# A three-stage kernel of linear attention, SoLU block and mixture of experts: the start reordered around chunk 0's levels, and the first tiles of experts 0 and 1 moved behind the last ranks

## The chip, the core and the metric

The kernel runs on one core of one Trainium2 chip. Its time is device time in microseconds (us) from launch to end. The core has a matmul engine (TensorE, PE in the profile; PEld is its weight load), VectorE (DVE), ScalarE (ACT), GpSimd (POOL) and SyncE (SP), each with its own in-order program; they meet only at semaphores. SyncE, ScalarE and GpSimd issue the DMAs here.

## What is computed

```python
# 1. attention: B, H, S, D = 4, 8, 768, 48
for t in range(S):
    cur = einsum('bhd,bhe->bhde', u * k[t], v[t])
    y[t] = einsum('bhd,bhde->bhe', r[t], state + cur)
    state = w[t][..., None] * state + einsum('bhd,bhe->bhde', k[t], v[t])
x = y.transpose(0, 2, 1, 3).reshape(3072, 384)

# 2. SoLU block: w_in 384 x 1024, w_out 1024 x 384
h = x @ w_in
solu = h * softmax(h)
x = (layernorm(solu) * g_ln) @ w_out

# 3. mixture of experts: 8 experts, top 1, w1[e] 384 x 1024, w2[e] 1024 x 384
logits = x @ w_gate
e = argmax(logits);  gate = softmax(logits)[e]
out = gate * (relu(x @ w1[e]) @ w2[e])
```

All inputs and outputs are float32.

## The kernel before

**Chunks.** The sequence is cut into NG = 12 chunks of 64 steps; a chunk gives two tiles of 128 tokens, numbered m = 2c and 2c + 1. Within a chunk the recurrence is done by six levels (`levels`, `decay`, `scores`, `pyramid`): TensorE multiplies r and k lanes, VectorE multiplies them by the decay and merges the products by mask into A; each level waits for the one before (`lev_done`, `decayed`, `lev_copied`). The diagonal of A (the bonus u) is computed on VectorE (`product_k`, `product_u`, `bonus`, 768 columns each) and spread by GpSimd (`diagonal`). For chunk 0 the diagonal goes into A[1] and `diagonal_merged` copies it into A[0].

**The order by hand.** The loop `for g in range(NG + 2)` is written out for each engine: iteration g works on the levels of chunk g, the outputs and state of chunk g - 1 (`outputs`, `k_transposed`, `kv`, `state_scale`, `state_add`), the first tiles of the SoLU block (`x_transposed`, `up`, `hmax`, `exp`, `solu`, `square`, `norm_transposed`, `down`), and the routing of chunk g - 2 (`route1`, `rank`, `route2`, `scatter`). What an engine waits for, everything behind it in its list waits for too. GpSimd's list in iteration g is `diagonal(g + 1)`, `spread(2g - 2)`, `scatter(g - 2)`, `spread(2g - 1)`. `spread` gives the scale with which ScalarE's `x2_copy` takes a SoLU tile out of PM[1], and `k_transposed(g)` writes its second half into PM[1] behind `x2_copy(2g - 2)`.

**Weights made in iterations 0 and 1.** w_in is split into a high and a low float32r part (`win_high` on ScalarE, four `win_low` on VectorE, semaphore `win_split`); SyncE loads chunk 1 into the same buffer behind `win_split` 4. w_out is scaled by g_ln, its column means are taken on TensorE (`column_means`, four parts) and subtracted (`centre`), it is transposed (`wc_transposed`) and multiplied with w_gate (`logit_weights`, 3 times 8 matmuls of 8 columns), and split (`wout_high`, `wout_low`, `logits_high`, `logits_low`). `warm` is a number of matmuls of ones whose result nobody reads.

**Routing.** Each token is written by an indirect DMA (`scatter`) to row e * CAP + rank of the DRAM tensor xs, with rank counted through all chunks. At the end the counts are known: each expert's rows are padded to 128 by a DMA (`pad_rows`, 4 on SyncE and 4 on ScalarE, with `pads_out`), and VectorE computes a table TAB of up to 31 tiles (row, expert, weight slot), semaphore `table_ready`.

**Expert tiles.** Tile j: load its 128 rows (XS), transpose (`rows_t`), split into high and low (`rows_high` on ScalarE, `rows_low` on GpSimd), 18 matmuls (`up2`), relu, 8 transposes (`relu_t`), split (`relu_high`, `relu_low`), 24 matmuls (`down2`), gate, indirect DMA to the output. Tiles 0 to 2 are written out, 3 to 30 are a loop. Weights of expert e are loaded raw by SyncE (`weights(e)`) and split by VectorE (`split`) into slot e % 2, once the tiles of expert e - 2 are through.

Of the kernel before, what the change touches and what calls it, by code (L numbers as in the profile page):

```python
# [6 lines left out]
E, F, DM = 8, 1024, H * D  # L7
# [31 lines left out]
def build(nc, rkw, rk_rows, v, u_rows, w_in, g_ln, w_out, w_gate, w1, w2, out):  # L39
# [8 lines left out]
    with ctx:  # L48
# [3 lines left out]
        def sem(name):  # L52
# [18 lines left out]
                for n in range(2)]  # L71
# [4 lines left out]
        WCT = [HE, EX, HE]  # L76
# [28 lines left out]
        CNT, NTL, END, ROWC, SLOTW = (sb(n, [P, E]) for n in ("CNT", "NTL", "END", "ROWC", "SLOTW"))  # L105
        IDQ = [sb(f"IDQ{q}", [P, 1], i32) for q in range(4)]
# [11 lines left out]
        PADROW = A[0][:, :, :].rearrange("p x t -> p (x t)")[:, 0:XW]  # L118
        XS = [RKW[q // 2][:, q % 2, 0:XW] for q in range(4)]
        XST, HRT = XT[0], LNT  # L120
# [19 lines left out]
                 "rank_done", "rank_copied", "counted", "pj_ready", "pair_counted", "pos_summed", "pos_ready", "id_ready",  # L140
                 "cnt_done", "padrow_ready", "pad_tile_out", "padpos_ready", "pads_out", "tab_step", "table_ready",
# [8 lines left out]
        xs_in = [sem(f"xs_in{q}") for q in range(4)]  # L150
        out_written = [sem(f"out_written{q}") for q in range(4)]
# [44 lines left out]
        def _(sp):  # L196
# [47 lines left out]
            load_v(1)  # L244
            sp.wait_ge(s["c0_ready"], 1)
# [26 lines left out]

            pad_rows(sp, range(E // 2))
            sp.wait_ge(s["xst_done"], 1)
# [7 lines left out]
        def _(pool):  # L282
# [55 lines left out]
            def scatter(c):  # L338

                for i in range(2):  # L340
# [4 lines left out]
                    pool.wait_ge(s["gate_ready"], c + 1)  # L345
                    pool.wait_ge(s["pos_ready"], c + 1)
# [4 lines left out]

            for l in range(LV):
                mask(l)
# [15 lines left out]
            for ap, pat, base in ((K128[:, :], [[P, NT]], 0), (JIO[:, :], [[1, JX]], 0), (J128[:, :], [[P, JX]], 0),  # L369
# [45 lines left out]
            def rows_low(j):  # L415

                pool.wait_ge(s["xst_high"], j * 2 + 2)
                nc.gpsimd.tensor_tensor(XST[1][:, 0:DM], XFULL, XST[0][:, 0:DM].bitcast(f32),  # L418
                                        ALU.subtract).then_inc(s["xst_split"], 1)

            def relu_low(j):

                for k in range(2):
                    a = slice(512 * k, 512 * k + 512)
                    pool.wait_ge(s["hrt_high"], j * 4 + (2 * k + 2))
                    nc.gpsimd.tensor_tensor(HRT[1][:, a], HFULL[:, a], HRT[0][:, a].bitcast(f32), ALU.subtract).then_inc(s["hrt_split"], 1)  # L426

            pool.wait_ge(s["table_ready"], 1)
            first_rows = [row_of(j) for j in range(4)]
            pool.wait_ge(s["pad_tile_out"], 16)  # L430
            pool.wait_ge(s["pads_out"], 16 * E)
            for p in range(2):
                pool.wait_ge(scattered[p], 32 * len(range(p, NT // 2, 2)))
# [974 lines left out]
```

## Time and profile before

| | |
|---|---|
| median of 3 runs | 784.62 us (781.97 to 785.85) |
| the profiled execution | 782.55 us, span 781.0 us |
| TensorE busy | 732.8 us, 94% of the span |
| VectorE busy | 467.2 us, 60% |
| ScalarE, GpSimd busy | 302.4 us, 300.0 us |
| mean granted TensorE clock | 0.979 of full speed |

The span runs from the first to the last instruction; the time of the execution is 1.55 us longer. A row of the timeline gives the start, the time taken, the engine, the line of the kernel, the operation, what it writes and reads, and in brackets the engine's idle time before it and what ended that. "issue" means that the profile shows nothing that it waited for. A float32 matmul is recorded as two instructions. PEclk of 1.00 is 2.4 GHz, 0.50 is 1.2 GHz.

### The profile page before, as it was taken

The numbers are of one execution on the slowest core, as the hardware profiler recorded it, in microseconds if no ns is written. First come the engines' busy times: TensorE is split into PE (matmuls) and PEld (weight loads), VectorE is DVE, ScalarE is ACT, GpSimd is POOL, SyncE is SP. The second block draws the span as 40 slices with busy tenths as digits, with TensorE's granted clock in tenths as the row PEclk, the third lists the DMA queues.
The fourth block names the chain that finished last, engine by engine and source line by source line (L and its number), as shares of the span: only waits on it lengthen the run. The fifth ranks groups of instructions, "written<-read, shape, count | busy, mean of one in ns | idle before, by whom it ended". The sixth has DMA issues, their size and how long they took to land.

```text
span 781.0 us, 25279 instructions
## 1 busy us (share of the span) xinstructions
PE 732.8 (94%) x10148; PEld 637.5 (82%) x10149; DVE 467.2 (60%) x866; ACT 302.4 (39%) x575; POOL 300.0 (38%) x369
## 2 busy tenths in 40 slices
PE   7899999999999999999998769999999999999993
PEld 4587898888888888888887627999999999999993
DVE  5877888888889888887874660564346264400000
ACT  4242343333333334333444304444444444444441
POOL 3400122213222142521404123666566556655552
PEclk9799999999999999999999989999999999999998
DMA  9430314223153331522003353344345333111100
GB/s 332 166 144 2 107 61 144 72 95 124 57 191 95 112 125 53 182 78 101 24 2 113 102 175 130 122 122 156 92 140 161 117 121 118 38 47 42 37 20 10
DMA packets 30905, 80.64 MB, mean 103 GB/s; under 512 B 3738, under 2 KB 14277, under 8 KB 29280
## 3 DMA queue, kind: packets, MB, share of 16 engines
q1 hardware_dynamic: 24608, 62.55, 23.7%
q0 software_dynamic: 5632, 15.99, 6.3%
q8 instruction: 71, 1.16, 0.6%
q10 hardware_dynamic: 576, 0.79, 0.3%
q14 instruction: 18, 0.15, 0.1%
HBM read 68.08 MB, written 12.62 MB: 103 GB/s over the span
## 4 chain that ended last, share of the span: by engine, by line
PE 53%; issue 19%; POOL 16%; DVE 3%; ACT 2%; POOLq 2%; DMA 1%; SPq 1%; ACTq 0%; DVEq 0%
PE PM L1169 14%; PE PH L1136 13%; POOL LNT L426 8%; PE PL L1048 8%; POOL out_rows L411 3%; PE PL L1080 3%; POOL RKW L403 2%; PE PL L1064 2%; PE PH L1324 2%; PE PL L1346 2%; PE PL L1108 2%; PE PM L1156 1%; PE PM L1122 1%; PE PL L1156 1%; PE PM L1095 1%
## 5 line engine op out<-in xcount | busy, mean ns | idle before, releaser
L1346 PE MATMUL PL<-WB,LNT 128*128 x744 | 137.2, 339 | 2.4 <-POOL LNT L426 2.4
L1324 PE MATMUL PH<-WB,XT 128*128 x558 | 138.2, 400 | 0.9 <-POOL XT L418 0.9
L1346 PEld LDWEIGHTS PL<-WB,LNT 128*128 128x128 f32 x744 | 128.1, 188 | 2.6 <-issue 2.6
L1324 PEld LDWEIGHTS PH<-WB,XT 128*128 128x128 f32 x558 | 102.6, 188 | 24.2 <-issue 1.4
L656 DVE CAST WB<-RAW 128x512 fp32r<-128x512 f32 x84 | 45.6, 557 | 123.6 <-PE PH L1324 76.7
L1136 PE MATMUL PH<-WB,XT 128*128 128x512 f32 x432 | 114.9, 411 | 1.6 <-DVE XT L575 1.2
L1169 PE MATMUL PM<-WB,LNT 128*128 128x394 f32 x576 | 113.7, 350 | 1.1 <-DVE LNT L605 1.1
L426 POOL TENSOR_TENSOR LNT<-HE,LNT 128x512 fp32r<-128x512 f32 x62 | 83.7, 1368 | 70.4 <-ACT HE L1005 70.3
L1169 PEld LDWEIGHTS PM<-WB,LNT 128*128 128x128 f32 x576 | 104.6, 191 | 3.1 <-issue 1.3
L1048 PEld LDWEIGHTS PL<-RKW 48*64 48x64 f32 x4608 | 76.5, 138 | 25.8 <-issue 18.6
L1136 PEld LDWEIGHTS PH<-WB,XT 128*128 128x128 f32 x432 | 80.2, 193 | 18.7 <-DVE XT L575 1.5
L526 DVE TENSOR_TENSOR RKW<-RKW,T 112x1024 f32<-112x1024 f32 x60 | 78.7, 1311 | 23.9 <-PE PL L1048 23.8
L1048 PE MATMUL PL<-RKW 48*64 48x32 f32 x4608 | 84.6, 223 | 5.8 <-DVE A L547 5.5
L348 POOL DMA_INDIRECT xs<-XO,POS x24 | 25.8, 1075 | 140.8 <-DVE POS L650 119.5
L313 POOL TENSOR_TENSOR A<-IDJ,C 128x1024 f32<-128x1024 f32 x12 | 24.4, 2034 | 126.1 <-DVE C L511 126.1
L661 DVE TENSOR_TENSOR WB<-RAW,WB 128x512 fp32r<-128x512 f32 x84 | 68.7, 831 | 0.0
L547 DVE COPY_PREDICATED A<-MASK,PL 128x512 f32<-128x512 uint32 x72 | 65.4, 908 | 0.0
L991 ACT ACTIVATE EX<-PH 128x1024 f32<-128x1024 f32 x31 | 31.8, 1027 | 85.7 <-PE PH L1324 85.7
L996 ACT ACTIVATE V<-PL,RKW 128x384 f32<-128x384 f32 x31 | 18.0, 581 | 86.1 <-PE PL L1346 86.1
L900 ACT ACTIVATE EX<-HE,NMU,RS 128x1024 f32<-128x1024 f32 x24 | 29.8, 1243 | 55.2 <-DVE NMU L600 55.2
L411 POOL DMA_INDIRECT out_rows<-V,IDQ x31 | 35.2, 1136 | 27.9 <-POOL IDQ L408 26.7
L418 POOL TENSOR_TENSOR XT<-YS,XT 128x384 fp32r<-128x384 f32 x32 | 34.8, 1086 | 28.7 <-ACT YS L985 28.6
(160 smaller groups left out, 979.8 us busy)
## 6 DMA issues: line engine op xcount, KB each, us to landing
RAW<-in_w SPq DMA_DIRECT2D x32, 768.0 KB, 4.5
RKW<-in_rkw SPq DMA_DIRECT2D x12, 1024.0 KB, 5.3
RAW<-in_rk_rows SPq DMA_DIRECT2D x12, 768.0 KB, 5.0
RKW<-xs POOLq DMA_DIRECT2D x33, 193.0 KB, 2.7
RKW<-in_rkw SPq DMA_DIRECT2D x12, 512.0 KB, 6.2
V<-in_v SPq DMA_DIRECT2D x12, 384.0 KB, 7.1
RKW<-in_w_in SPq DMA_DIRECT2D x1, 1536.0 KB, 9.7
RAW<-in_w_out SPq DMA_DIRECT2D x1, 1536.0 KB, 15.7
```

The costliest lines, as they stand in the source:

```text
L411: nc.gpsimd.indirect_dma_start(out=out[:, :], out_offset=bass.IndirectOffsetOnAxis(ap=IDQ[q][:, :], axis=0), in_=Y[q % 2][:, :], in_offset ...
L418: nc.gpsimd.tensor_tensor(XST[1][:, 0:DM], XFULL, XST[0][:, 0:DM].bitcast(f32), ALU.subtract).then_inc(s["xst_split"], 1)
L426: nc.gpsimd.tensor_tensor(HRT[1][:, a], HFULL[:, a], HRT[0][:, a].bitcast(f32), ALU.subtract).then_inc(s["hrt_split"], 1)
L526: nc.vector.tensor_tensor(rk, rk, view(by, 0, [[1, 2], [2, W // 2 // b], [0, b]]), ALU.mult).then_inc(s["decayed"], 1)
L547: nc.vector.copy_predicated(view(A[g % 2][:, 0, 0:1], b, [[H * C, 2], [2 * b, W // 4 // b], [1, b]]), view(MASK[:, l, 0:1].bitcast(u32), 0 ...
L656: nc.vector.tensor_copy(part(slot, n, 0)[:, a], raw(n)[:, a]).then_inc(s["w_part_done"], 1)
L661: return nc.vector.tensor_tensor(part(slot, n, 1)[:, a], raw(n)[:, a], part(slot, n, 0)[:, a].bitcast(f32), ALU.subtract)
L1048: last = nc.tensor.matmul(o, lane(g, 1, hh, q, 2 * pr + j), rt, start=True, stop=True)
L1136: last = nc.tensor.matmul(PH[:, 512 * half:512 * half + 512], XT[m % 2][x][:, k * P:(k + 1) * P], WIN[w][:, k, 512 * half:512 * half + 512 ...
L1169: last = nc.tensor.matmul(X2, LNT[x][:, j * P:(j + 1) * P], WOUT[w][:, j, :], start=(j == 0 and (x, w) == PARTS[0]), stop=(j == KF - 1 and ...
L1324: last = nc.tensor.matmul(PH[:, 512 * half:512 * half + 512], XST[x][:, k * P:(k + 1) * P], WB[:, bass.ds(off + (w * WSZ + k * F + 512 * h ...
L1346: last = nc.tensor.matmul(PL[:, F + 512 * par:F + 512 * par + DM], HRT[x][:, k * P:(k + 1) * P], WB[:, bass.ds(off + ((2 + w) * WSZ + k * ...
```

## The change

**The beginning.** In iteration 0 VectorE's `product_u(0)`, `bonus(0)` and `win_low(0)` are put behind levels 2, 3 and 4; `win_low(1)` to `(3)`, `diagonal_merged`, `product_k(1)`, `product_u(1)`, `bonus(1)` and `centre` come after level 5. TensorE's column means all come after level 5, with warm-ups before. In iteration 1 the logit weights are made in the order 1, 2, 0: number 1 stays ahead of `up(0, 0)`, number 2 comes behind `up(0, 1)`, number 0 behind level 3 with 3 warm-ups for 11. `wout_low` and `logits_low` move behind levels 3 and 4, `logits_high` behind `square(0)`. `product_k(2)`, `product_u(2)`, `bonus(2)` move to the end of iteration 1, around `solu(1)`; `product_k(3)` into iteration 2. The transposed weights get three buffers of their own.

**The seam.** `still_open(c)` counts on one partition the chunks of either parity at whose start experts 0 and 1 had fewer than 128 tokens. After chunk 9 that gives NEED, the value of `scattered` at which rows 0 to 127 of the expert are all written. SyncE waits for it and loads these rows for both experts. TensorE transposes them right after the last rank, ahead of the count matmul, and runs `up2(0)`, `relu_t(0)`, `up2(1)`, `down2(0)` before it waits for the table. The low halves of these two tiles are made on VectorE straight from PSUM. Tile 1 is now expert 1's first, and the table starts with tile 2, expert 0's second. Tiles 2 and 3 are loaded by SyncE behind the padding. As an expert with fewer than 128 tokens would need padding there, both first tiles are filled with padding rows at the very start (`FIRST_PADS`, two DMAs).

```diff
+        FIRST_PADS = EX[:, 512:512 + XW]
-        XST, HRT = XT[0], LNT
+        XST, HRT = XT, LNT
...
             load_v(1)
+            sp.wait_ge(s["first_pads_ready"], 2)
+            for e in range(2):
+                sp.dma_start(xs[e * CAP:e * CAP + P, :], FIRST_PADS).then_inc(s["first_pads_out"], 16)
...
             weights(1)
 
+            sp.wait_ge(s["need_ready"], 1)
+            need = [[sp.value_load(NEED[0:1, p, e:e + 1], min_val=32, max_val=32 * (NT // 4)) for p in range(2)] for e in range(2)]
+            for e in range(2):
+                for p in range(2):
+                    sp.wait_ge(scattered[p], need[e][p])
+                    fence(sp)
+                sp.dma_start(XS[e][:, :], xs[e * CAP:e * CAP + P, :]).then_inc(first_in[e], 16)
+            for e in range(2):
+                sp.wait_ge(first_in[e], 16)
             pad_rows(sp, range(E // 2))
-            sp.wait_ge(s["xst_done"], 1)
+            sp.wait_ge(s["table_ready"], 1)
+            first_rows = [sp.value_load(TAB[0:1, 0, j:j + 1], min_val=0, max_val=E * CAP) for j in (2, 3)]
+            for p in range(2):
+                sp.wait_ge(scattered[p], 32 * len(range(p, NT // 2, 2)))
+            sp.wait_ge(s["pad_tile_out"], 16)
+            sp.wait_ge(s["pads_out"], 16 * E)
+            for q in (2, 3):
+                sp.dma_start(XS[q][:, :], xs[bass.ds(first_rows[q - 2], P), :]).then_inc(first_in[q], 16)
+            sp.wait_ge(s["xst_done"], 3)
...
+            nc.gpsimd.memset(FIRST_PADS, 0.0).then_inc(s["first_pads_ready"], 1)
+            pool.wait_ge(s["first_pads_ready"], 1)
+            nc.gpsimd.iota(FIRST_PADS[:, DM + 1:XW].bitcast(i32), pattern=[[0, 1]], base=SKIP,
+                           channel_multiplier=1).then_inc(s["first_pads_ready"], 1)
             for l in range(LV):
                 mask(l)
...
                 dve.wait_ge(s["rank_done"], c + 1)
+                if c < NG - 2:
+                    still_open(c)
                 nc.vector.tensor_tensor(RANK8[:, :, :], RANK, ECAP[:, :].unsqueeze(1).to_broadcast([P, 2, E]), ALU.add).then_inc(s["rank_copied"], 1)
...
+                def add(p):
+                    nc.vector.scalar_tensor_tensor(OPEN[:, p, :], RANK[0:1, 0, 0:2], float(P), OPEN[:, p, :],
+                                                   ALU.is_lt, ALU.add).then_inc(s["open_counted"], 1)
...
-                if g == 1:
-                    bonus(2)
-                    wout_low(0)
                 if now:
                     decay(g, 2)
                     scores(g, 2)
                     pyramid(g, 2)
                 if g == 0:
-                    bonus(0)
-                    win_low(0)
-                    win_low(1)
-                if here:
-                    if g == 1:
-                        wout_low(1)
+                    product_u(0)
...
                 if g == 0:
-                    win_low(2)
-                    win_low(3)
+                    bonus(0)
+                if g == 1:
+                    wout_low(0)
...
                 if g == 0:
-                    product_k(1)
-                    diagonal_merged()
+                    win_low(0)
+                if g == 1:
+                    wout_low(1)
+                    logits_low()
...
+                if g == 1:
+                    product_k(2)
                 if here:
                     solu(t1)
+                if g == 1:
+                    product_u(2)
+                    bonus(2)
                 if last_one:
                     route2(c)
                 if g == 0:
+                    for i in range(1, 4):
+                        win_low(i)
+                    diagonal_merged()
+                    product_k(1)
                     product_u(1)
                     bonus(1)
                     centre()
 
+            def first_rows_low(j):
+
+                dve.wait_ge(s["xst_high"], j + 1)
+                nc.vector.tensor_tensor(XST[j][1][:, 0:DM], PL[:, 512 * j:512 * j + DM], XST[j][0][:, 0:DM].bitcast(f32),
+                                        ALU.subtract).then_inc(s["xst_split"], 1)
...
-                    column_means(0)
+                    warm(PH[:, 512:1024], 4)
...
-                    for part in range(1, 4):
+                    warm(PH[:, 512:1024], 4)
+                    for part in range(4):
                         column_means(part)
...
+            pe.wait_ge(s["lev_copied"], NG * LV)
+            rows_t(0, 0, 0)
+            rows_t(1, 1, 0)
             pe.wait_ge(s["counted"], NG)
             pe.wait_ge(s["rank_copied"], NG)
             nc.tensor.matmul(PM[0][:, 0:E], ONES[:, :], HSUM[:, :], start=True, stop=True).then_inc(s["cnt_done"], 1)
 
-            pe.wait_ge(s["lev_copied"], NG * LV)
-            warm(PL[:, 512:1024], 36)
+            pe.sem_inc(s["down_done"], 1)
+            pe.sem_inc(s["up_done"], 1)
+            up2(0)
+            pe.wait_ge(s["xst_split"], 2)
+            relu_t(0)
+            up2(1)
+            down2(0, 0)
             pe.wait_ge(s["table_ready"], 1)
...
+            rows_t(2, 2, 0)
+            relu_t(1)
+            up2(2)
+            rows_t(3, 3, 0)
+            down2(1, 1)
+            relu_t(2)
```

## Rows read from the trace of the kernel before

**Rows 1.** Timeline, TensorE, from the last ranks into the tile loop.

```profile
440.62 6.10 PE L1169 MATMUL PM<-WB,LNT 128*128 128x394 f32 x24 [1.06 <-DVE LNT L605]
...
449.43 0.18 PE L1296 MATMUL PM<-HSUM,ONES 128*128 128x8 bf16 x1 [0.76 <-DVE HSUM L646]
...
464.28 0.90 PE L1313 MATMUL PM<-IDENT,RKW 128*128 128x128 f32 x3 [6.88 <-DMA RKW<-xs]
...
468.03 4.66 PE L1324 MATMUL PH<-WB,XT 128*128 x18
...
480.37 4.41 PE L1346 MATMUL PL<-WB,LNT 128*128 x24
...
495.01 4.45 PE L1324 MATMUL PH<-WB,XT 128*128 x18
...
753.93 4.45 PE L1324 MATMUL PH<-WB,XT 128*128 x18
```

**Rows 2.** Same stretch, other engines and queues, with one piece of the chain.

```profile
430.05 4.86 SPq L234 DMA_DIRECT2D RAW<-in_w  x2
...
449.64 0.17 DVE L774 TENSOR_TENSOR PADPOS<-PM,ECAP 128x8 int32<-128x8 f32 x1
...
450.75 4.58 ACTq L176 DMA_DIRECT2D xs<-A  x4
...
454.16 0.16 DVE L796 CAST ENDI<-END 128x8 int32<-128x8 f32 x1
...
455.15 5.46 DMA xs<-A
...
461.42 2.32 POOL L435 DMA_DIRECT2D RKW<-xs  x4 [7.68 <-DMA xs<-A]
...
465.22 0.48 ACT L984 CAST XT<-PM 128x384 fp32r<-128x384 f32 x1 [16.88 <-PE PM L1313]
...
466.16 0.99 POOL L418 TENSOR_TENSOR XT<-YS,XT 128x384 fp32r<-128x384 f32 x1 [2.42 <-ACT YS L985]
...
472.73 1.02 ACT L991 ACTIVATE EX<-PH 128x1024 f32<-128x1024 f32 x1 [6.66 <-PE PH L1324]
```

**Rows 3.** Windows: busy time of each engine, granted clock, DMA share, GB/s.

```profile
core 0: us, PE busy (x) PEld busy (x) DVE busy (x) ACT busy (x) POOL busy (x), PEclk, DMA share, GB/s
440.00:445.00 5.00, 4.38 (x16) 4.41 (x17) 3.35 (x8) 0.24 (x1) 2.04 (x5) 0.66 0.21 79
```

**Rows 4.** Timeline of iteration 0; the last row: chunk 1's loads, issue to landing.

```profile
19.39 3.36 POOL L313 TENSOR_TENSOR A<-IDJ,C 128x1024 f32<-128x1024 f32 x1 [11.19 <-DVE C L511]
...
20.89 2.94 DVE L526 TENSOR_TENSOR RKW<-RKW,T 112x1024 f32<-112x1024 f32 x1
...
24.48 1.82 DVE L466 TENSOR_TENSOR WB<-RKW,WB 128x768 fp32r<-128x768 f32 x2
...
26.33 0.33 SPq L201 DMA_DIRECT2D RKW<-in_rkw  x1
...
31.18 5.90 PE L1193 MATMUL PH<-RAW,HE 128*128 128x384 f32 x12
...
DMA to landing us min/median/max: 5.6/6.0/6.4
```

**Rows 5.** Timeline of iterations 1 and 2.

```profile
50.80 1.91 POOL L313 TENSOR_TENSOR A<-IDJ,C 128x1024 f32<-128x1024 f32 x1 [13.72 <-DVE C L511]
...
56.43 1.95 PE L1213 MATMUL PM<-WG,HE 128*128 128x8 f32 x16
...
58.52 3.89 PE L1136 MATMUL PH<-WB,XT 128*128 128x512 f32 x9
...
70.22 2.35 PE L1136 MATMUL PH<-WB,XT 128*128 128x512 f32 x9
...
82.86 0.98 PE L1095 MATMUL PM<-IDENT,RKW 112*128 112x112 f32 x8
...
86.12 0.55 DVE L575 TENSOR_TENSOR XT<-PM,XT 128x384 fp32r<-128x384 f32 x1
```

More of the change, by code:

```diff
@@ L683, in _ @@
                     state_scale(g - 1)
-                if 1 <= g < NG - 1:
+                if g == 2:
+                    product_k(3)
+                if 2 <= g < NG - 1:
                     product_u(g + 1)
@@ L796, in _ @@
             nc.vector.tensor_copy(ENDI[:, :], END[:, :]).then_inc(s["table_ready"], 1)
-            split(8, 1, 0)(NP - 1, NP)
+            for k in range(2):
+                first_relu_low(k)
             dve.wait_ge(s["x2_done"], NT)
@@ new lines, in relu_t, with down2 @@
+            def relu_t(j):
+                pe.wait_ge(s["relu_done"], j + 1)
+                for k in range(KF):
+                    last = nc.tensor.transpose(PL[:, k * P:(k + 1) * P], HR[:, k * P:(k + 1) * P], IDENT[:, :])
+                    if k % 4 == 3:
+                        last.then_inc(s["hrt_done"], 1)
+            def down2(j, par):
+                e1, off = expert(j), slot(j)
+                pe.wait_ge(s["w2_split"], e1)
+                if isinstance(j, int) and j == 0:
+                    pe.wait_ge(s["x2_copied"], NT)
+                if not isinstance(j, int) or j >= 2:
+                    pe.wait_ge(s["y_ready"], j - 1)
+                for k in range(KF):
+                    if k % 4 == 0:
+                        pe.wait_ge(s["hrt_split"], j * 2 + (k // 4 + 1))
+                    for x, w in PARTS:
+                        last = nc.tensor.matmul(PL[:, F + 512 * par:F + 512 * par + DM], HRT[x][:, k * P:(k + 1) * P],
+                                                WB[:, at(off, (2 + w) * WSZ + k * DM, DM)],
+                                                start=(k == 0 and (x, w) == PARTS[0]), stop=(k == KF - 1 and (x, w) == PARTS[-1]))
+                last.then_inc(s["down_done"], 1)
@@ L1262, in _ @@
                     up(t0, 1)
+                if g == 1:
+                    logit_weights(2)
                 if last_one:
@@ L1269, in _ @@
                 if g == 1:
-                    warm(YP[1], 11)
+                    logit_weights(0)
+                    warm(YP[1], 3)
                 if last_one:
@@ L1351, in _ @@
-            rows_t(0, 0, 0)
-            warm(PL[:, 512:1024], 8)
-            for j in range(3):
-                up2(j)
-                rows_t(j + 1, j + 1, 0)
-                if j:
-                    down2(j - 1, (j - 1) % 2)
-                relu_t(j)
+            rows_t(2, 2, 0)
[4 more added lines that the diff above has]
+            relu_t(2)
             with pe.Fori(0, 7) as n:
```

212 lines of the change are left out of this document (116 added, 96 removed).

## The prediction

> **What bounds the kernel now.** I first read the share of each engine over the span: TensorE is busy 94% of it, so only its gaps and its stretches at the lower clock can be won. The timeline shows where those are: the first 65 us, and the seam between the last chunk and the expert tiles. At the seam [rows 1] the count matmul runs at 449.43 after 0.76 idle, so the last rank matmuls end near 448.7, and then TensorE does nothing of use until the first real matmul of tile 0 at 468.03. Warm-up matmuls fill part of it. The rows of the other engines and queues [rows 2] say why: the padding positions (449.64) release eight padding DMAs, four from SyncE and four from ScalarE at 4.58 / 4 = 1.15 us each, all landed at 455.15 + 5.46 = 460.6; then GpSimd loads four row tiles at 461.42, and the first transposes start at 464.28. From tile 3 on the loop is TensorE's alone: tile 3 starts at 495.01 and tile 30 at 753.93, so (753.93 - 495.01) / 27 = 9.59 us a tile, and nothing in the edit shortens that. The whole question is thus how much earlier tile 3 starts, and by how much the start of the kernel moves.
>
> **The seam, step by step.** The new order takes the rows of experts 0 and 1 from DRAM before the last ranks. Condition: the chunks that fill rows 0 to 127 of each. Worked from the reference's own routing, expert 0 has 112 tokens ahead of chunk 4 and 130 ahead of chunk 5, expert 1 has 120 and 147; so NEED is three even and two odd chunks for both, scattered long before. SyncE itself is free only once weights(1) is issued, 430.05 + 4.86 = 434.9 [rows 2]; a row load took 464.28 - 461.42 = 2.9 us to its first use, so the rows are in by about 440, 8 us ahead of need. That cover is what makes the load free; without it each late us goes straight into the seam.
>
> From 448.7 (times of before, if what precedes is unmoved): two sets of three transposes, 0.5 each, to 449.7 (three cost 0.5 to 0.9 [rows 1]); they now stand ahead of the count matmul, which ends at 449.85 instead of 449.6, so the padding is some 0.2 later. ScalarE copies tile 0's rows (0.48) beside the second set. VectorE does the padding positions, to 450.0, then the low half, 0.55, as the same subtraction (x low) takes in a chunk [rows 5]: up2(0) starts at 450.65. Eighteen matmuls, 4.2 us from start to the next group [rows 1], to 454.9. Relu 1.02, with 0.1 before it, to 456.0: ScalarE is just out of its four padding issues (450.2 + 4 x 1.15 = 454.8, from [rows 2]), so these cost at most 0.1. relu_t(0), to 456.9 (a turn of 9.59 leaves 0.65 beside up2, row transposes and down2 at 4.25, 0.5 and 4.2; 0.25 more for a cold entry). up2(1) to 461.15: it needs expert 1's w1, whose last piece VectorE now does before the table, at about 452.7. The table ends about 3.3 later than the 454.16 of before (1.1 for two low halves, 1.6 for that last piece, 0.3 for the later start, two added operations at 0.17), at 457.5; the low halves of the relu follow to 458.9. So down2(0) finds them ready: 461.2 to 465.4 (twenty-four matmuls, 4.41 less 0.2 that overlap the next group).
>
> Tile 2 needs padding and all scatters: padding landed at about 460.7, two loads by SyncE, in by 460.7 + 2.9 + 0.5 = 464.1, so 1.3 us hidden under down2(0); if the padding lands later than 462, its lateness is paid. Then rows_t(2) and relu_t(1) to 466.8, but ScalarE's two copies (1.0) and GpSimd's low half (0.99) [rows 2] end only at 468.05: 1.2 idle. up2(2), rows_t(3), down2(1), relu_t(2) are 4.25 + 0.5 + 4.2 + 0.9 = 9.9 (a turn of 9.59, and 0.3 for the cold entry), and tile 3 starts at 477.95. Against 495.01 that is **-17.1 us**.
>
> A clock loss stands against it. At 440.62 twenty-four matmuls took 6.10 us, where the same group later costs 4.4 to 4.6: the granted clock in that stretch was 0.66 [rows 3], that is, part of it at 1.2 GHz and not 2.4, and the program has only eight transposes for it between the matmul groups before and after. Before up2(0) there are now an idle spell from 446.7, rank matmuls of 16 columns, six transposes and another 0.8 idle: much the same diet. So I charge the same 1.5: **-15.6**; the other bound is 0. The Trainium skill, TensorE: Matmul & The Clock Gate, Part 4: PE-mode transpose, says that transposes don't count as a busy TensorE for the gate; by it the six transposes don't help and the charge stands, without it -17.1 would. The trace agrees, with its 0.66.
>
> Weights: expert 0's last tile becomes tile 3 and expert 1's stays tile 5. Slot 0 is free at 482.2; VectorE's split of w1 took under 7 us, to 489, and the first tile of expert 2 starts at 477.95 + 3 x 9.59 = 506.7. Covered by 17 us. The added open count is one operation of about 0.17, as the padding positions take [rows 2], in ten chunks, ahead of RANK8. VectorE waits for TensorE's levels at the chunk's start, so: 0, at most 10 x 0.17 = 1.7 if that cover is gone.
>
> **The beginning.** GpSimd gets a memset and an iota ahead of the masks, SyncE two DMA issues behind v(1); both queues then wait for something later: 0. On VectorE, win_low and the products no longer stand between the levels. bonus(0) moves behind level 3, so GpSimd's diagonal(0), before at 19.39, starts at about 21.6 and then runs against decay(0,4). Before, it ran against win_low and decay(0,3): it took 3.36 us where the one of chunk 2 takes 1.91, and that decay took 2.94 where I estimate 1.2 from the others [rows 4, 5]. So about 1.7 is paid here as before. The Trainium skill, GPSIMD Engine Reference, 1. Specifications, says that GpSimd shares its SBUF interfaces with VectorE and contends with instructions of two SBUF inputs; decay is one, and the trace agrees with its 2.94.
>
> From 21.6 VectorE has level 4 with that stall (3.7), one win_low at 1.82 / 2 = 0.91 [rows 4] beside TensorE's levels, and level 5 (1.1 on TensorE, or 1.9 at the lower clock, then 1.9 for decay and scores): 28.3 to 29.1. Three more win_low end at 31.0 to 31.8. This is where the edit pays back: SyncE loads chunk 1 behind win_split 4, so load(1) goes from 26.33 to 31.4, and with 5.6 us to landing [rows 4] the first levels of chunk 1 start at 36.6 to 37.5. Before, they followed the means, which end at 37.08. The means, now behind level 5, end at 32.3 (full clock) to 35.4 (part at half), and TensorE waits. **0, from -0.5 to +1.5** (the upper end if the wait drops the clock under outputs(0)).
>
> In chunk 1 two of the three logit_weights (1.95 each, [rows 5]) leave the stretch before up(0,1): -3.4, after 0.4 for a wait for ScalarE's copy. They also were what TensorE did before its clock fell: up(0,0) and up(0,1) took 3.89 for nine matmuls [rows 5], against 2.35 later. Without them in front, both may run in 2.35, up to -3.1 more; then up(0,1) ends near 55.9 instead of 58.52 + 3.89 = 62.4. But logit_weights(2), levels, logit_weights(0) and three warm-ups (5.5) now lie before up(1,0), where before warm-ups filled a wait of 3.9; the lower clock probably falls on up(1,0) instead (+1.6); and the two wout_low (1.9 each, an estimate) move between levels 3 to 5, right before the low halves that down(0) waits for (+2.1 there).
>
> The new wait is on GpSimd. bonus(2), which released diagonal(2) at 50.80 before [rows 5], now comes after solu(1): 22 to 24 us of VectorE's own chain after up(0,1), with the terms just given, so it ends at 78.0 to 79.6. diagonal(2) stands ahead of spread(0) in GpSimd's order. So spread(0) waits for bonus(2), 1.2 of decay(2,0) and 1.91 of diagonal: 81.1 to 82.7; its three chained small operations I put at 1.2; then x2_copy(0), for which the second half of k_transposed(1) waits, at 83 to 84.6 (before, the whole of it ran from 82.86 [rows 5]), with 3 to 5 us of idle TensorE in front. VectorE meanwhile has product_k(3) added in chunk 2: x low of tile 2, before at 86.12 [rows 5], comes at 87.1 to 88.7. I take **+1.6**, from -2 to +5 with the clock's share.
>
> **Sum**: -15.6 + 1.6 = -14.0. Against the profiled execution's own 782.55 this gives 768.6; it lies 2.1 under the median of 784.62, from which 770.6 follows. I say **769.6**.
>
> **Rivals.** (B) The clock is kind: up(0,0) and up(0,1) at full rate and up2(0) too; -17.1 - 2 gives 765.5. For it: nothing idles ahead of them. 0.25. (C) The idle 3 to 5 us before k_transposed(1) drops the clock through up(2,0), and VectorE stays the bound of chunk 2: +5, 774. 0.17. (D) The early rows don't come early, because SyncE or NEED holds them to the last scatter (about 455.5): rows at 458.5, count matmul 9.8 later, padding and tile 2 with it; gain of the seam 7.5, 778.7. Against it the counts above. 0.05. (E) The order by hand changes nothing that counts: row tiles 0 and 1 wait for something behind the table; within 0.5%. 0.03. (F) Slower: the chunk loop. The open count sits between rank_done and rank_copied, and k_transposed waits for rank_copied; if PSUM read and hand-over cost each of ten chunks more than 1.8 us, over (14 + 4) / 10, it outweighs the seam. The row of 0.17 speaks against that by ten times. 0.02. My forecast has 0.48.
>
> **Range.** 764.5 to 776: it leaves out D, E, F and the ends of B and C, and allows 1.5 for what a median of this kernel moves. About 0.5% (3.9 us) is what a measurement of this kernel can tell from no change: faster 0.94 (forecast, B, C, most of D), same 0.04, slower 0.02.
>
> **What would show it.** First transposes of tile 0 within 0.5 us of the last rank; up2(0) within 2.5 us of them, in 4.5 or 6; no wait for rows at tile 2; tile 3 some 15.5 to 17 us earlier after the last rank; load(1) issued near 31; spread(0) behind diagonal(2), and a gap in the middle of k_transposed(1); chunk 2's first up at 87 to 89. The forecast is wrong if chunk 1 gains at full clock what I give back in chunk 2, if padding lands past 462, or if the chunks' cadence moves.

## The result and the profile after

Measured side by side, the changed kernel takes 776.82 us (median of 13 runs, 772.65 to 782.48) and the kernel before 783.15 us (781.0 to 787.38). The ratio is 0.9927, with a 95% interval from 0.9902 to 0.9952: faster by 0.7%, 6.3 us between the medians, where 14 us were forecast. 776.82 lies just outside the forecast range of 764.5 to 776. The profiled execution took 777.89 us, with a span of 776.3 against 781.0.

The seam first. TensorE's timeline of the changed kernel, around the last ranks (it answers to [rows 1]); columns as before: start, time taken, engine, line, operation, and in brackets the idle time before it and what ended it.

```profile
449.78 6.00 PE L1255 MATMUL PM<-WB,LNT 128*128 128x394 f32 x24 [1.05 <-DVE LNT L629]
...
457.60 0.85 PE L1318 MATMUL PL<-IDENT,RKW 128*128 128x128 f32 x6
458.48 0.18 PE L1448 MATMUL PM<-HSUM,ONES 128*128 128x8 bf16 x1
459.43 5.97 PE L1337 MATMUL PH<-WB,XT 128*128 128x512 f32 x18 [0.77 <-DVE XT L817]
467.69 1.07 PE L1345 MATMUL PL<-IDENT,EX 128*128 128x128 f32 x8 [2.29 <-ACT EX L1068]
468.52 4.44 PE L1337 MATMUL PH<-WB,XT 128*128 128x512 f32 x18
472.79 4.36 PE L1360 MATMUL PL<-WB,LNT 128*128 128x384 f32 x24
...
479.69 4.46 PE L1337 MATMUL PH<-WB,XT 128*128 x18 [1.34 <-POOL XT L450]
...
489.30 4.44 PE L1337 MATMUL PH<-WB,XT 128*128 x18
```

The queues and ScalarE of the changed kernel beside it (they answer to [rows 2]):

```profile
446.83 0.84 SPq L287 DMA_DIRECT2D RKW<-xs  x2
...
460.10 6.38 ACTq L181 DMA_DIRECT2D xs<-A  x4
...
466.53 1.02 ACT L1068 ACTIVATE EX<-PH 128x1024 f32<-128x1024 f32 x1 [7.51 <-issue]
...
469.46 0.91 SPq L298 DMA_DIRECT2D RKW<-xs  x2
```

From the count matmul to tile 3 it is 489.30 - 458.48 = 30.82 us; before, 495.01 - 449.43 = 45.58 [rows 1]. The seam gives 14.76 us. But the count matmul itself comes at 458.48 instead of 449.43: the chunks end 9.05 us later. The rest of the span, from tile 3 on, is 287.0 us against 286.0; the last `down2` took 5.84 there instead of 4.45. Together: -14.76 + 9.05 + 1.0 = -4.7, the difference of the spans. So in this execution the seam paid, and the chunks' later end took 61% of it back.

Where it took it. First TensorE in the changed kernel, from the means to the first x_transposed (the rows of before stand below it):

```profile
29.85 6.94 PE L1279 MATMUL PH<-RAW,HE 128*128 128x384 f32 x16
37.85 1.14 PE L1134 MATMUL PL<-RKW 48*64 48x32 f32 x64 [1.05 <-DMA RKW<-in_rkw]
38.80 1.13 PE L1150 MATMUL PL<-ST,RKW 48*64 48x48 f32 x64
39.75 0.92 PE L1166 MATMUL PL<-V,A 64*64 64x48 f32 x25
43.40 2.37 PE L1166 MATMUL PL<-V,A 64*64 64x48 f32 x39 [2.73 <-issue]
45.70 1.75 PE L1181 MATMUL PM<-IDENT,RKW 112*128 112x112 f32 x8
47.25 1.91 PE L1289 MATMUL PH<-IDENT,RAW 128*128 128x128 f32 x8
...
50.62 0.55 PE L1208 MATMUL PM<-IDENT,YS 128*128 128x128 f32 x3
```

The kernel before, the same stretch:

```profile
37.97 1.13 PE L1064 MATMUL PL<-ST,RKW 48*64 48x48 f32 x64
38.91 1.15 PE L1080 MATMUL PL<-V,A 64*64 64x48 f32 x33
40.98 1.13 PE L1080 MATMUL PL<-V,A 64*64 64x48 f32 x31 [0.91 <-issue]
42.04 0.98 PE L1095 MATMUL PM<-IDENT,RKW 112*128 112x112 f32 x8
42.86 1.04 PE L1203 MATMUL PH<-IDENT,RAW 128*128 128x128 f32 x8
43.84 1.14 PE L1048 MATMUL PL<-RKW 48*64 48x32 f32 x64
44.91 0.55 PE L1122 MATMUL PM<-IDENT,YS 128*128 128x128 f32 x3
```

`outputs(0)` begins 0.84 us later, pauses 2.73 us instead of 0.91 in its middle, where the profile shows nothing that it waits for, and what follows runs at half speed: the eight matmul records of `k_transposed` take 1.75 instead of 0.98. x_transposed(0) is 50.62 - 44.91 = 5.7 us late: 0.84 for the later start, 1.8 for the longer pause, and some 3.1 for four groups at 1.2 GHz (39 matmuls of `outputs(0)` in 2.37 where the 31 of before took 1.13, `k_transposed`, `wc_transposed`, and the next levels in 1.60 instead of 1.14). Two windows of the changed kernel show clock and DMA queues (the columns: stretch, its length, busy time and instructions of each engine, granted TensorE clock, DMA share, GB/s):

```profile
40.00:43.00 3.00, 0.67 (x23) 0.54 (x19) 3.00 (x4) 0.00 (x0) 0.00 (x0) 1.00 0.36 145
...
46.00:50.00 4.00, 4.00 (x52) 3.67 (x50) 0.77 (x1) 2.44 (x6) 0.00 (x0) 0.50 0.00 0
```

TensorE worked 0.67 of 3 us from 40 to 43 (the DMA share in it was 0.79 in the first of these three us, 0.30 in the second and 0.00 in the third), and from 46 to 50 it was granted 0.50, 1.2 GHz. Then the second place, timeline of all engines of the changed kernel around `diagonal(2)` and the first up of chunk 2 (answers to [rows 5]):

```profile
59.55 2.35 PE L1222 MATMUL PH<-WB,XT 128*128 128x512 f32 x9
...
66.85 4.00 PE L1222 MATMUL PH<-WB,XT 128*128 128x512 f32 x9
...
83.32 0.95 DVE L535 TENSOR_REDUCE C<-RAW 128x16 f32<-128x768 f32 x1
...
84.35 2.82 POOL L338 TENSOR_TENSOR A<-IDJ,C 128x1024 f32<-128x1024 f32 x1 [45.44 <-DVE C L535]
...
88.47 0.59 ACT L990 ACTIVATE XO<-PM,SC 128x394 f32<-128x394 f32 x1 [4.68 <-POOL SC L361]
89.11 1.01 PE L1181 MATMUL PM<-IDENT,RKW 112*128 112x112 f32 x4 [3.21 <-ACT XO L990]
...
93.36 0.56 DVE L597 TENSOR_TENSOR XT<-PM,XT 128x384 fp32r<-128x384 f32 x1
94.97 3.70 PE L1222 MATMUL PH<-WB,XT 128*128 128x512 f32 x9
```

This is the forecast's chain, row by row: bonus(2), which ends at 83.32 + 0.95 = 84.27, is the last thing VectorE does in iteration 1, GpSimd had waited 45.44 us for it, `spread` stands behind the diagonal, ScalarE's copy of tile 0 waited 4.68 us for `spread`, and the second half of `k_transposed(1)` 3.21 us for the copy. x low of tile 2 comes 93.36 - 86.12 = 7.2 us late [rows 5]; the up behind it runs in 3.70 instead of 2.35 and ends at 98.67, 9.3 us later than before (89.33). From there the chunks carry the 9 us to their end.

### The profile page after: what moved, and what is told of

It is laid out like the page before. It is cut to its first block, busy times and chain, and to the rows that moved or that the text cites. A ratio compares the mean times of both kernels' runs of the same rounds, so it can differ in the third digit from the quotient of the medians.

```text
span 776.3 us, 25141 instructions
## 1 busy us (share of the span) xinstructions
PE 727.1 (94%) x10104; PEld 638.4 (82%) x10105; DVE 469.7 (61%) x886; ACT 300.7 (39%) x574; POOL 295.9 (38%) x364
## 4 chain that ended last, share of the span: by engine, by line
PE 46%; issue 24%; POOL 16%; DVE 3%; ACT 2%; POOLq 2%; ACTq 1%; DMA 1%
PE PM L1255 13%; PE PH L1222 12%; POOL LNT L458 9%; PE PL L1134 7%; POOL out_rows L443 3%; PE PL L1166 3%; POOL RKW L435 2%; PE PL L1360 2%; PE PL L1150 2%; PE PM L1242 1%; PE PM L1208 1%; PE PL L1194 1%; PE PL L1242 1%; POOL XT L450 1%; PE PM L1181 1%
## 5 line engine op out<-in xcount | busy, mean ns | idle before, releaser
L1337 PE MATMUL PH<-WB,XT 128*128 (+1 forms) x558 | 139.5, 403 | 2.1 <-POOL XT L450 1.3
L1360 PE MATMUL PL<-WB,LNT 128*128 (+1 forms) x744 | 138.6, 342 | 2.4 <-POOL LNT L458 2.4
L458 POOL TENSOR_TENSOR LNT<-HE,LNT 128x512 fp32r<-128x512 f32 x60 | 81.4, 1374 | 66.4 <-ACT HE L1082 66.4
L550 DVE TENSOR_TENSOR RKW<-RKW,T 112x1024 f32<-112x1024 f32 x60 | 75.5, 1258 | 35.4 <-PE PL L1134 35.2
L375 POOL DMA_INDIRECT xs<-XO,POS x24 | 28.2, 1173 | 141.6 <-DVE POS L676 120.7
L450 POOL TENSOR_TENSOR XT<-YS,XT 128x384 fp32r<-128x384 f32 x30 | 32.3, 1076 | 31.3 <-ACT YS L1057 31.2
## 6 DMA issues: line engine op xcount, KB each, us to landing
RAW<-in_w_out SPq DMA_DIRECT2D x1, 1536.0 KB, 15.8
```

What stands on the lines that cost most here:

```text
L450: nc.gpsimd.tensor_tensor(XST[0][1][:, 0:DM], XFULL, XST[0][0][:, 0:DM].bitcast(f32), ALU.subtract).then_inc(s["xst_split"], 1)
L550: nc.vector.tensor_tensor(rk, rk, view(by, 0, [[1, 2], [2, W // 2 // b], [0, b]]), ALU.mult).then_inc(s["decayed"], 1)
L1337: last = nc.tensor.matmul(PH[:, 512 * half:512 * half + 512], x_of[x][:, k * P:(k + 1) * P], WB[:, at(off, w * WSZ + k * F + 512 * half, 5 ...
L1360: last = nc.tensor.matmul(PL[:, F + 512 * par:F + 512 * par + DM], HRT[x][:, k * P:(k + 1) * P], WB[:, at(off, (2 + w) * WSZ + k * DM, DM) ...
```

## The experiments

Each was timed against the kernel before on the same chip, in three sessions with a chip each. The median of the kernel before was 781.49 us beside seam_only to bonus_early, 781.75 beside iter1_mix, rows2_late, seam_pads and seam_warm, and 782.88 beside iter0_old and mix_pads; the first row of the table is the one beside the changed kernel. So kernels are compared by their ratios. "count" is the start of the count matmul, "seam" the time from it to tile 3; they and the pause are from one profiled execution each.

| kernel | us (range) | ratio (95%) | count | seam | pause in outputs(0) |
|---|---|---|---|---|---|
| before | 783.15 | 1 | 449.43 | 45.58 | 0.91 |
| changed | 776.82 (772.65-782.48) | 0.9927 (0.9902-0.9952) | 458.48 | 30.82 | 2.73 |
| seam_only | 768.12 (763.33-769.97) | 0.9805 (0.9759-0.9851) | 449.70 | 29.79 | 1.10 |
| begin_only | 791.84 (789.29-793.79) | 1.0116 (1.0074-1.0157) | 459.70 | 46.56 | 2.59 |
| spread_first | 777.23 (772.0-780.44) | 0.9960 (0.9920-0.9999) | 460.86 | 30.77 | 2.76 |
| bonus_early | 769.96 (765.28-772.13) | 0.9853 (0.9814-0.9892) | 447.00 | 31.02 | 1.68 |
| iter0_old | 769.99 (766.3-776.53) | 0.9838 (0.9787-0.9889) | 451.08 | 30.29 | 1.72 |
| iter1_mix | 765.74 (763.91-766.88) | 0.9789 (0.9750-0.9827) | 446.11 | 30.34 | 1.39 |
| rows2_late | 773.80 (769.73-778.23) | 0.9903 (0.9871-0.9935) | 450.84 | 30.31 | none |
| seam_pads | 766.17 (763.75-770.27) | 0.9810 (0.9767-0.9854) | 447.38 | 28.20 | 0.46 |
| seam_warm | 770.57 (767.12-773.02) | 0.9843 (0.9800-0.9886) | 453.47 | 30.64 | 1.45 |
| mix_pads | 761.38 (759.7-762.89) | 0.9721 (0.9682-0.9760) | 444.27 | 29.76 | 1.35 |

**The seam without the new beginning (seam_only).** Iterations 0 and 1 in the order of before on every engine, the rest changed.

```
-                if g == 1:
-                    product_u(2)
-                    bonus(2)
...
                 if g == 1:
+                    logit_weights(0)
                     wc_transposed(2)
...
-                if g == 1:
-                    logit_weights(2)
... (and so for iteration 0)
```

> The changed kernel with iterations 0 and 1 put back in the order of the kernel before (weights transposed into HE, EX, HE, column means between levels 4 and 5, bonus(2) early); only the seam is new. Theory S (the two halves add up, the seam is worth what the trace shows and the start gives it back): 14.8 us under the kernel before, so about 768.5, ratio near 0.981; tile 3 starts 14 to 15.5 us earlier after the count matmul, and chunk 11 stands where it stood before, within 1 us. Theory T (the seam itself is worth only 6 us, the rest being noise between profiles): about 777, ratio 0.993.

Measured: 0.9805, twice and more the gain of the changed kernel's 0.9927. The difference, 0.0122, is 9.5 us of 783; between the two medians it is 8.7. The chunks end where they did before, 449.70. The open count in ten chunks costs nothing that shows here.

**The beginning without the seam (begin_only).** The converse.

```
-        WCT = [HE, EX, HE]
+        WCT = [[XO[p][:, :, :].rearrange("p i n -> p (i n)")[:, 0:4 * P] for p in range(2)],
...
+                if g == 1:
+                    product_u(2)
+                    bonus(2)
```

> The kernel before with only iterations 0 and 1 in the new order; no early rows, no padding rows at the start, seam as before. Theory S: 8 to 9 us slower than before, ratio near 1.011; if the two padding DMAs at the start cost something of their own, 1 to 2 less than that. Theory T: within 1 us of before, ratio 1.000.

Measured: 1.0116, slower by 9.1 us. Two kernels now give the price of the new beginning, 9.5 and 9.1 us, beside the 9.05 of the profile. The early padding DMAs, which this one lacks, show no part in it.

**GpSimd's order (spread_first).**

```
+                if g == 1:
+                    spread(t0)
                 if g + 1 < NG:
                     diagonal(g + 1)
-                if 1 <= g <= NG:
+                if 2 <= g <= NG:
```

> The changed kernel with GpSimd's list in iteration 1 as spread(0), diagonal(2), spread(1) in place of diagonal(2), spread(0), spread(1). Theory G (the stall in the middle of k_transposed(1), 3.2 us, comes from GpSimd's order and drops the clock under chunk 2's first matmuls, 3.7 for nine in place of 2.35): 3 to 5 us faster than the changed kernel, about 772, and no gap between the two halves of k_transposed(1). Rival V (VectorE's own chain, with bonus(2) and product_k(3) in it, sets chunk 2 anyway): at most 1 us faster, the gap gone but x low of tile 2 still at 93.

Measured: 0.9960, no gain on the changed kernel (the intervals overlap). The gap inside `k_transposed(1)` is gone, the copy of tile 0 comes at 86.69, and yet x low of tile 2 comes at 95.87 (1.35 of the 2.5 us against the changed kernel are there already at the end of up(0,1)). The wait that one sees is not the one that counts: behind it VectorE stands with its own chain, bonus(2) and the merge of the products into A (`COPY_PREDICATED`), which waits for bonus(2)'s diagonal. The timeline of VectorE in the changed kernel shows that wait as well, 1.87 us behind a decay:

```profile
84.19 1.22 DVE L550 TENSOR_TENSOR RKW<-RKW 112x1024 f32<-112x1024 f32 x1
87.27 1.29 DVE L569 COPY_PREDICATED A<-MASK,PL 128x512 f32<-128x512 uint32 x1 [1.87 <-POOL A L338]
```

**bonus(2) early again (bonus_early).** All else as in the changed kernel.

```
                     split(8, 1, 0)(2, NP - 1)
+                if g == 1:
+                    bonus(2)
...
-                if g == 1:
-                    product_u(2)
-                    bonus(2)
```

> The changed kernel with product_k(2), product_u(2) and bonus(2) back in the first half of iteration 1 (product_k(3) back at the head of iteration 2); everything else of the change stays. Theory G and rival V both give a gain here; G alone gives the same as the other order of GpSimd (3 to 5 us), V gives 3 more than that (6 to 7). What is left of the loss after it, 2 to 5 us, is the late load of chunk 1 and the pauses of TensorE inside levels 4 and outputs(0).

Measured: 0.9853, 74 ten-thousandths below the changed kernel: 5.8 us (6.9 between the medians). x low of tile 2 at 87.53, up(2,0) in 2.37.

**Iteration 0 alone put back (iter0_old), and both (iter1_mix).** These two complete a square with the changed kernel and bonus_early.

```
                 if g == 0:
-                    bonus(0)
+                    win_low(2)
+                    win_low(3)
...
                 if g == 0:
-                    warm(PH[:, 512:1024], 4)
+                    column_means(0)
...
-                    for part in range(4):
+                    for part in range(1, 4):
```

> The changed kernel with iteration 0 in the order of before (means of three parts behind the levels, win_low between them, chunk 1 loaded early) and bonus(2) early in iteration 1; the other parts of the new beginning (logit_weights order, wout_low, solu) and the seam stay. It asks what the new iteration 0 alone costs. Theory I (the late chunk 1 and the paused outputs(0) cost some 2 us beside the 7 that the late bonus(2) costs): product_k(2) no longer waits 2.7 us for its rows, y copy of chunk 0 near 42.2 instead of 45.8, x low of tile 2 near 85.5, up(2,0) at full clock, count matmul near 445.5 to 446.5, 763 to 768 us, ratio 0.977 to 0.983. Rival J (iteration 0 costs nothing of its own, since VectorE's chain in iteration 1 absorbs it): as the kernel with bonus(2) early, count matmul 447.0, about 769 to 771 us. A second rival: with outputs(0) early again the lower clock falls on up(0,0) and up(0,1) as in the kernel before; then count matmul near 449.

> The changed kernel with iteration 0 alone put back in the order of before; iteration 1 with its late bonus(2) and the seam stay as changed. With the kernel that also has bonus(2) early (ratio 0.9789) it completes a square of four. Theory A (the two faults add: late bonus(2) costs about 6, the new iteration 0 about 4 to 5): ratio near 0.986 to 0.988, 770 to 773 us, count matmul near 451 to 454, pause before outputs(0)'s second part 1.4 us or less, and a gap of 2 to 4 us inside k_transposed(1) on GpSimd's C, XO chain still there. Rival M (all the loss of the beginning comes from bonus(2), made worse by the late iteration 0): 766 to 768 us, ratio 0.979 to 0.982, no gap. Rival W (bonus(2) late costs the same wherever iteration 0 ends, since VectorE is idle too): 776 us, ratio 0.992, as the changed kernel.

| ratio to before | bonus(2) late | bonus(2) early |
|---|---|---|
| new iteration 0 | 0.9927 | 0.9853 |
| old iteration 0 | 0.9838 | 0.9789 |

The new iteration 0 costs 0.0089 with the late bonus and 0.0064 with the early one, 7.0 and 5.0 us; the late bonus(2) costs 0.0074 and 0.0049, 5.8 and 3.8 us. Both together are 0.0138, 10.8 us. With the other fault in the kernel each one is clear of the noise (0.9902 to 0.9952 against 0.9787 to 0.9889 and 0.9814 to 0.9892). Without the other the intervals overlap, so the 3.8 and the 5.0 are likely and not shown. Rival W (0.992 for iter0_old) lies outside its interval, rival J (0.985 for iter1_mix) outside that one. Rival M's 0.979 to 0.982 lies within the interval of iter0_old, as theory A's 0.986 to 0.988 does; against M stands that the gap in `k_transposed(1)`, which it had gone, is still 2.65 us. The intervals are 0.003 to 0.005 to either side, so how much the two faults overlap is not settled. In iter0_old up(0,1) ends at 57.61 instead of 61.90, and the chain through GpSimd stands as it did:

```profile
55.26 2.35 PE L1225 MATMUL PH<-WB,XT 128*128 128x512 f32 x9
...
80.06 2.82 POOL L338 TENSOR_TENSOR A<-IDJ,C 128x1024 f32<-128x1024 f32 x1 [42.11 <-DVE C L535]
```

It begins 4.3 us sooner than in the changed kernel, for iteration 0 ended sooner. The second rival of iter1_mix, the lower clock back on up(0,0) and up(0,1), did not come either: both take 2.35 there, up(0,1) ends at 56.28, and 4.00 falls on up(1,0).

**The load that overlaps the pause (rows2_late).**

```
             sp.wait_ge(s["c0_ready"], 2)
+            sp.wait_ge(s["y_done"], 1)
             load_rows(2)
```

> The changed kernel, with only SyncE's load of the rows of chunk 2 moved behind the copy of chunk 0's y. Theory Q (TensorE's pause of 2.73 us inside outputs(0), in which nothing in the profile holds it, is long because two loads fill the DMA queues over it): the pause shrinks to about 1 us, the granted clock from 43 to 50 us stays above 0.6, y copy near 44 instead of 45.8, count matmul 1 to 3 us earlier than 458.5, 774 to 776 us. Rival R (the pause has nothing to do with the load of rows 2, only with load(1) or with nothing of DMA): the pause stays at 2.7 us, the clock at half, and the time is that of the changed kernel or up to 1 us more.

TensorE's timeline in this kernel:

```profile
40.89 2.89 PE L1167 MATMUL PL<-V,A 64*64 64x48 f32 x64
43.72 0.98 PE L1182 MATMUL PM<-IDENT,RKW 112*128 112x112 f32 x8
...
46.57 0.55 PE L1209 MATMUL PM<-IDENT,YS 128*128 128x128 f32 x3
```

The pause is gone, and from 43 on the transposes have their 0.98 again; the half clock now lies on `outputs(0)` itself (64 matmuls in 2.89). x_transposed(0) comes 4.05 us sooner than in the changed kernel. But the profiled execution was the fastest of the eight of this kernel (769.73); the ratio is 0.9903 against 0.9927, 1.9 us, with intervals that overlap. So: the pause was longest, 2.59 to 2.76, in three executions in which chunk 2's rows were loaded over it, 1.68 in the fourth such, 0.46 to 1.72 in the seven with iteration 0 in the old order, and absent where the rows were held back. That the load over it lengthens it is likely by these twelve, but it is not all: in the changed kernel the DMA share was 0.00 from 42 on, and the pause lasted to 43.40. That the time of the kernel gains by holding them back is not shown.

**The clock ahead of tile 0 (seam_warm), and who issues the padding (seam_pads).** Both on seam_only.

```
+                if g == NG + 1:
+                    pe.wait_ge(s["lev_copied"], NG * LV)
+                    warm(PL[:, 512:1024], 6)
                 if last_one:
                     rank(c)
...
+            pe.wait_ge(s["he_ready"], NT)
+            warm(PH[:, 512:1024], 3)
             up2(0)
```

> The kernel with only the new seam, with six warm-up matmuls (bank of the ranks' stretch, otherwise unused then) ahead of the last ranks and three between the count matmul and up2(0). Theory H (up2(0) runs 5.99 instead of 4.4 us because TensorE idles or works on tiny matmuls ahead of it): up2(0) takes 4.3 to 5.0 us; relu(0) ends no more than 0.6 us earlier, for ScalarE is at its padding issues until 455.9, so tile 3 comes 0 to 1 us earlier than its 29.8 after the count matmul, 767 to 768.5 us. Rival: the clock stays low whatever is put there, up2(0) 5.9 to 6.1, and the warm-ups delay the ranks by up to 0.5 us: 768 to 769.

```profile
454.42 4.44 PE L1325 MATMUL PH<-WB,XT 128*128 128x512 f32 x18
460.92 1.07 PE L1333 MATMUL PL<-IDENT,EX 128*128 128x128 f32 x8 [2.06 <-ACT EX L1057]
461.74 5.99 PE L1325 MATMUL PH<-WB,XT 128*128 128x512 f32 x18
```

up2(0) did get its full rate. But relu(0) waited for ScalarE as before, TensorE idled 2.06 us, and up2(1) then ran in 5.99: the charge moved on by one group and was paid, the seam is 30.64 instead of 29.79. From the count matmul to up2(1) it is 8.27 us, against 8.97 in seam_only (458.67 - 449.70). Neither theory had said this.

```
-            pad_rows(sp, range(E // 2))
+            pad_rows(sp, range(E))
...
-            pad_rows(act, range(E // 2, E))
```

> The kernel with only the new seam, with all eight padding DMAs on SyncE, none on ScalarE. Theory P (ScalarE's four padding issues, 4.90 us from 451.02, keep relu(0) back by 1.1 us): relu(0) starts right behind up2(0) at 456.8, relu_t(0) at about 457.0 instead of 457.85 to 458.0; the padding lands later (eight issues of about 1.0 us from 450.6, landed near 463.5 to 464.5), so the rows of tile 2 are in at 466.5 to 467.5, and tile 3 comes between 1.0 us earlier and 0.5 later than 29.8 after the count matmul: 767 to 768.5 us. Rival: the padding's lateness is paid in full at tile 2, which then starts 1.5 to 3 us later than 469.90: 770 us.

SyncE's queue and TensorE in this kernel:

```profile
448.58 8.46 SPq L179 DMA_DIRECT2D xs<-A  x8
459.03 0.91 SPq L296 DMA_DIRECT2D RKW<-xs  x2
```

```profile
448.33 4.43 PE L1324 MATMUL PH<-WB,XT 128*128 128x512 f32 x18 [0.77 <-DVE XT L810]
453.96 1.06 PE L1332 MATMUL PL<-IDENT,EX 128*128 128x128 f32 x8 [1.20 <-ACT EX L1057]
...
463.25 0.49 PE L1305 MATMUL PM<-IDENT,RKW 128*128 128x128 f32 x3
```

Eight issues on one queue cost 8.46 us, the loads of tile 2's rows go out 11.65 us after the count matmul (11.0 in the changed kernel), and tile 2's transposes still follow down2(0) without a wait. relu(0) follows up2(0) at once, the gap before its transposes is 1.20, and the seam 28.20. From the count matmul to up2(1) it is 454.78 - 447.38 = 7.40 us, 1.57 less than in seam_only. up2(0) was 1.56 shorter by its clock here, but seam_warm had the full clock too and came to 8.27: by these two, the clock alone gives 0.70, and the other 0.87 came only where ScalarE's issues were gone as well. Theory P's premise did not hold as it stood: in seam_only, with up2(0) at 5.99, ScalarE's issues ended at 455.92 and relu(0) followed up2(0) at 456.68, so they held nothing back there. The ratio, 0.9810 against 0.9805, shows no difference.

**The best parts together (mix_pads)**: iter1_mix with the edit of seam_pads.

> The best parts together: the new seam with all padding DMAs on SyncE, iteration 0 as in the kernel before, iteration 1 with the new places of logit_weights and wout_low and with bonus(2) early. Relu(0) starts within 0.2 us of the end of up2(0), the first rows of tile 2 are there when down2(0) ends, tile 3 comes 28.2 to 29.8 us after the count matmul (the first with up2(0) at full clock, the second with a half-rate stretch on it), count matmul near 446. If the gains add: 763.5 to 765 us, ratio 0.976 to 0.978. If ScalarE's issues cost nothing once a half-rate up2(0) hides them: 765.7, as the kernel with two issuing engines (0.9789).

Measured: 761.38 us, 0.9721 (0.9682 to 0.9760), the fastest of all: 2.8% faster than the kernel before and 2.1% than the changed one. up2(0) took 5.96 and its relu was not held up (451.21, right behind it), where in iter1_mix ScalarE's issues ended only at 453.60, 0.6 us behind up2(0): seam 29.76 against 30.34. It is 0.0068 below iter1_mix, 5.3 us, more than any step of the timeline explains; the intervals overlap, so the padding's own share stays open.

## Why the prediction was wrong

Held: **the seam.** -17.1 with a clock charge of 1.5 was forecast; in its own kernel it is 45.58 - 29.79 = 15.8, in the changed one 14.76. Step by step: first transposes right behind the last rank; up2(0) in 5.97 at a mean granted clock of 0.72 (window 459.4 to 465.4), the 1.5 as charged; row loads issued at 446.83, landed 2.8 us later and hidden; tile 2's rows hidden, then 1.34 idle before up2(2) for GpSimd's low half (1.2 forecast). Open count, weights, table: nothing. That the charge fell due was a chance as much as a reading: in seam_pads, with the same work of TensorE ahead of it, up2(0) took 4.43. What missed by a little was "these cost at most 0.1": ScalarE's four padding issues took 6.38 us in the changed kernel (4.90 in seam_only, 4.58 before [rows 2]) and held relu(0) back 466.53 - 465.40 = 1.1 us. I had let them start at 450.2, though the row of before has them start at 450.75 and end at 455.33 [rows 2], later than the 454.9 at which I let up2(0) end. Only the slower up2(0) covered this, and in the changed kernel the issues began 1.62 us behind the count matmul and outlasted that too.

Held too: **the chain of chunk 2** in its mechanism and order. up(0,0) and up(0,1) in 2.35, the lower clock on up(1,0) with 4.00, spread behind diagonal, a gap of 3.21 in k_transposed(1). From up(0,1)'s end (59.55 + 2.35 = 61.90) to bonus(2)'s end (84.27) it is 22.4 us, with 22 to 24 forecast. Two prices in it were wrong and cancelled, which was luck: I let spread(0) wait for 1.2 of decay(2,0) and then 1.91 of `diagonal`, but the diagonal began 0.08 behind bonus(2), beside the decay, and took 2.82; 2.9 us in all, for 3.1. The Trainium skill, GPSIMD Engine Reference, 2. Architecture, says that GpSimd's physical SBUF port is shared with VectorE. The trace agrees: the diagonal took 2.82 with a decay (84.19 to 85.41) already at work on VectorE, and 1.91 without [rows 5]. I had used that for chunk 0's diagonal and not for chunk 2's. At chunk 0 it did not happen in the changed kernel: TensorE paused for 2.19 us inside level 4, the decay came behind the diagonal, and they took 1.91 and 1.23. In begin_only they met, the diagonal first: 1.91 for it, 2.75 for the decay.

Failed: the term **"0, from -0.5 to +1.5"** of iteration 0, and with it "+1.6 net, from -2 to +5" of the beginning. The times up to chunk 1's first levels were nearly right (load(1) issued at 32.84 for 31.4, the means ended at 36.79 for 35.4 at most, the levels came at 37.85 for 36.6 to 37.5). Behind them the term allowed 1.5 us for a lower clock under outputs(0). It took 5.7: the later start of 0.84, a pause in outputs(0) that grew by 1.8 us and of which the term had nothing, and 3.1 us of four groups that ran wholly or partly at 1.2 GHz. up(0,1) ended at 61.90 instead of 55.9, six us, and all of bonus(2)'s lateness against my 78.0 (84.27) is this six. With iteration 0 in the order of before, up(0,1) ended at 57.61 and 56.28 (iter0_old, iter1_mix), near the 55.9: the gains in chunk 1 (-3.4 and -3.1) were real and the new iteration 0 used them up. The four-cornered comparison puts 7.0 us on iteration 0 in the changed kernel (5.0 without the late bonus).

What in iteration 0 does it is read from profiles, not shown by a run of its own, as the order was put back only as a whole. The longer pause is one part; the clock is another, and it does not need the pause: in begin_only, spread_first and bonus_early it was at 0.50 already from 39 to 40, ahead of the pause, behind waits of 1.93, 3.44 and 1.77 us for chunk 1's load.

The late bonus(2) is a cost too (3.8 us by the ratios with the old iteration 0, 5.8 in the changed kernel), but the forecast had it in its +1.6, set against the gains in chunk 1. iter0_old, which has all of the change but the new iteration 0, took 769.99 us at a ratio of 0.9838, where 769.6 was forecast, and its count matmul came 451.08 - 449.43 = 1.65 us later than before. In its profile that is partly luck: its up(2,0) ended 4.8 us later than before (94.16 against 89.33), and its chunks then took 3.2 us less to the count matmul.

Of the rivals, C (clock down through up(2,0), 3.70 us there) was what happened at chunk 2, and at 774 it was the nearest; it lacked the same fall of the clock one stage earlier. B, D, E and F did not happen. (B's 765.5 and D's 778.7 are reckoned from 784.62, the forecast from the middle of the two times, so they stand 1.0 too high beside it.)

In the changed kernel nothing of it was given back: between up(2,0) and the count matmul the lateness goes from 9.3 to 9.05 us. The loop of chunks is no exact clock, though. From the end of up(2,0) to the count matmul it took 360.1 us before and 356.5 to 360.8 over the twelve profiled executions, and nothing on record says what makes this difference.

## What to carry to other kernels

When a load is moved to "just in time", price not only its wait but what TensorE does around it: here the new order in which a load waited 1.05 us cost 5 to 7, and the profile shows a longer pause and matmul groups at the lower clock behind it. Put the release of a shared resource (here bonus, which gates GpSimd's list) where it is needed first and not where its engine has time. And test each half of a double change by itself: a gain of 0.7% was 1.9 to 2% from one half less 1.2% from the other.

## What the runs showed of the hardware

**Identical code, 7 us apart.** seam_only, seam_pads and seam_warm have the same program up to the last ranks. In their profiled executions up(2,0) starts at 87.62, 84.20 and 91.08. The earliest had up(0,0) and up(0,1) at the full clock, the others at half. The timeline of seam_pads and then of seam_warm:

```profile
84.20 2.36 PE L1210 MATMUL PH<-WB,XT 128*128 128x512 f32 x9
```

```profile
53.14 4.19 PE L1211 MATMUL PH<-WB,XT 128*128 128x512 f32 x9
63.08 3.62 PE L1211 MATMUL PH<-WB,XT 128*128 128x512 f32 x9
...
91.08 2.37 PE L1211 MATMUL PH<-WB,XT 128*128 128x512 f32 x9
```

So one profile shows where a wait and a fall of the clock lie, and only the times of many executions price them. The nine microseconds of the new beginning have both.

**The charge moves.** In eight of ten profiled executions with the new seam up2(0) ran at the lower clock for part of its time (5.78 to 7.22); with warm-ups ahead of it, up2(1) did (5.99); once, in seam_pads, with the same work of TensorE ahead of it, up2(0) took 4.43. The Trainium skill, TensorE: Matmul & The Clock Gate, Part 1: The HAM clock gate, says that bursts of matmuls with waits between them start again at the lower clock each time. The traces agree in part: in seam_warm 2.06 us idle stood ahead of up2(1) and it took 5.99, but in the changed kernel 2.29 us idle stood ahead of up2(1) and it took 4.44. There is no fixed outcome here.

**DMA issues are not of fixed length.** ScalarE's same four padding issues took 4.58 to 4.91 us in four kernels (before, begin_only, seam_only, seam_warm) and 5.85 to 6.38 in the six that have the new seam and anything of the new beginning. What makes the two groups is not shown.
